# Spreading the key copies of a unit over three steps of ScalarE

**Trace summary.** The page is one execution under the profiler, slowest core; times in us unless marked ns, Lnnn a source line. Parts: engine busy times, 40 slices in busy tenths (PEclk is TensorE's granted clock), DMA queues, the critical chain, the costliest instruction groups (busy, mean ns, idle before and its releaser), DMA issues.

```text
span 594.7 us, 9805 instructions
## 1 busy us (share of the span) xinstructions
PE 571.9 (96%) x2921; PEld 472.0 (79%) x2922; DVE 329.0 (55%) x823; ACT 261.0 (44%) x565; POOL 185.7 (31%) x196
## 2 busy tenths in 40 slices
PE   5899999899999999999999999999999999999996
PEld 3788888788888888888787888888787877878784
DVE  5766677769436551222356478854847547483700
ACT  4787877972245542112335554343333233231500
POOL 4552225104250002000004133215647575453311
PEclk9999999999999999999999999999999999999998
DMA  8975668523368642111166413413112111100100
GB/s 188 182 204 135 152 153 254 181 87 124 122 117 251 227 150 90 53 36 53 39 193 197 142 53 107 123 36 107 35 36 72 33 40 35 36 1 0 72 35 35
DMA packets 80875, 62.23 MB, mean 105 GB/s; under 512 B 46768, under 2 KB 65600, under 8 KB 80832
## 3 DMA queue, kind: packets, MB, share of 16 engines
q1 hardware_dynamic: 71664, 44.62, 27.9%
q10 hardware_dynamic: 6176, 8.67, 4.6%
q0 software_dynamic: 2992, 8.42, 3.8%
HBM read 49.62 MB, written 12.07 MB: 104 GB/s over the span
## 4 chain that ended last, share of the span: by engine, by line
PE 82%; ACT 5%; DVE 5%; DMA 3%; issue 3%; SPq 1%; ACTq 0%; POOLq 0%; POOL 0%; DVEq 0%
PE ps L1022 6%; PE ps L1024 6%; PE ps L1023 6%; PE ps L961 5%; PE ps L962 5%; PE ps L963 5%; PE ps L816 4%; PE ps L858 4%; PE ps L818 4%; PE ps L860 4%; PE ps L817 4%; PE ps L859 4%; PE ps L738 3%; PE ps L951 3%; PE ps L953 3%; PE ps L952 3%
## 5 line engine op out<-in xcount | busy, mean ns | idle before, releaser
L1022 PE MATMUL ps<-xops,wops 128*128 128x512 f32 x168 | 66.0, 393 | 3.8 <-ACT raw L1356 3.8
L1023 PE MATMUL ps<-xops,wops 128*128 128x512 f32 x168 | 65.4, 389 | 0.0
L1024 PE MATMUL ps<-xops,wops 128*128 128x512 f32 x168 | 65.4, 389 | 0.0
L597 POOL TENSOR_TENSOR x2in<-x2in,sorted__53 128x512 f32<-128x512 f32 x12 | 13.4, 1119 | 135.4 <-DMA x2in<-y_sorted 134.7
L1097 ACT ACTIVATE pr<-sm,smin 128x184 f32<-128x184 f32 x96 | 42.3, 444 | 7.4 <-DVE smin L1459 6.8
L858 PE MATMUL ps<-wx,hT 128*128 (+1 forms) x112 | 44.9, 401 | 0.7 <-DVE hT L1580 0.7
L816 PE MATMUL ps<-wx,xT 128*128 (+1 forms) x112 | 45.4, 405 | 0.0
L818 PE MATMUL ps<-wx,xT 128*128 (+1 forms) x112 | 43.9, 392 | 0.0
L860 PE MATMUL ps<-wx,hT 128*128 (+1 forms) x112 | 43.9, 392 | 0.0
L817 PE MATMUL ps<-wx,xT 128*128 (+1 forms) x112 | 43.8, 391 | 0.0
L859 PE MATMUL ps<-wx,hT 128*128 (+1 forms) x112 | 43.8, 391 | 0.0
(11 more groups left out here) (277 smaller groups left out, 1413.4 us busy)
## 6 DMA issues: line engine op xcount, KB each, us to landing
raw<-in_moe_w_dram SPq DMA_DIRECT2D x24, 512.0 KB, 5.4
xin<-x_in_slots ACTq DMA_DIRECT2D x16, 256.0 KB, 2.7
y_sorted<-ysb ACTq DMA_DIRECT2D x14, 256.0 KB, 2.0
vm<-in_v_dram SPq DMA_DIRECT2D x16, 192.0 KB, 3.8
raw<-in_moe_w_gate_dram SPq DMA_DIRECT2D x12, 256.0 KB, 3.1
raw<-in_moe_w_val_dram SPq DMA_DIRECT2D x12, 256.0 KB, 3.3
raw<-in_moe_w_out_dram SPq DMA_DIRECT2D x12, 256.0 KB, 3.8
x2in<-y_sorted SPq DMA_DIRECT2D x12, 256.0 KB, 3.5
```

The costliest lines, as they stand in the source:

```text
L1022: mm(o, wh, xh, start=(fresh and kk == 0), stop=False, skip_group_check=True)
L1023: mm(o, wh, xl, start=False, stop=False, skip_group_check=True)
L1024: last = mm(o, wl, xh, start=False, stop=(ends and kk == 1), skip_group_check=True)
```

**Old kernel.**

| what | value |
|---|---|
| time, median of 3 runs | 599.68 us (598.64 to 600.15) |
| the profiled execution's own time | 596.56 us |
| its span | 594.7 us |
| TensorE matmul busy | 571.9 us (96%) |
| VectorE busy | 329.0 us (55%) |
| ScalarE busy | 261.0 us (44%) |
| share of TensorE in the chain that ended last | 82% |
| share of ScalarE in that chain | 5% |
| granted TensorE clock, mean | 0.997 |

**Task.**

```python
# q, k, v: batch 2, 8 heads, 768 positions, 64 elements
k_sum = k.reshape(B, H, nb, block, D).max(axis=3)        # blocks of 32 keys
v_sum = v.reshape(B, H, nb, block, D).mean(axis=3)
scores_l = scale * np.matmul(q, k.transpose(0, 1, 3, 2))
mask_l = np.abs(pos[:, None] - pos[None, :]) < 16
scores_s = scale * np.einsum('bhsd,bhnd->bhsn', q, k_sum) + np.log(block)
scores_all = np.concatenate([np.where(mask_l, scores_l, -1e9), scores_s], axis=-1)
a = np.exp(scores_all - max); a = a / sum
attn = np.matmul(a, np.concatenate([v, v_sum], axis=2))
...                                                      # then 8 experts, then silu(x@g)*(x@val)@out
```

**Change tried.** Piece 3, the second large copy, is issued after step 5 instead of after step 4. Pieces 0 and 1 stay after step 3 and piece 2 after step 4. What waits for them is not changed.

```diff
                 if unit + 1 < NSTEP // TQ:
-                    for piece in {3: (0, 1), 4: (2, 3)}.get(t, ()):
+                    for piece in {3: (0, 1), 4: (2,), 5: (3,)}.get(t, ()):
                         copy_k(unit + 1, (unit + 1) % 2, piece)
```

**After the run.** Change in run time: -0.37%.

| what | before | changed |
|---|---|---|
| time, median of 22 runs each | 599.35 us | 597.59 us |
| ratio to before, 95% interval | | 0.9963 (0.9946 to 0.998) |
| the profiled execution's own time | 596.56 us | 597.13 us |
| its span | 594.7 us | 595.3 us |
| ScalarE in the chain that ended last | 5% | 2% |

The ratio stands for 2.2 us less (0.0037 x 599.35), against a forecast of 2.1 us less. The two profiled executions do not show this: the span after is 0.6 us longer. So the gain has to be read in the stage that was changed. First the page of the changed kernel: span, busy times, and the chain that ended last, by engine.

What follows compares the result with a forecast made beforehand. TensorE was taken to bound the attention, except at one wait for ScalarE in each unit. The terms 5 x 0.28 + 0.35 + 0.4 = 2.15 us less gave 597.6 us, range 596.2 to 599.3 us.

Steps and rivals of the forecast that it cites:

- A middle handover wins its whole wait: Plain handover between attention units: TensorE's idle 0.30 us before step 5's first multiplication goes; booked as 5 x 0.28 us.
- The moved copy is just in time: Turning of the next queries: moved key copy ends at 52.42, turning wants to start at 52.57; nothing or 0.05 us off.
- strongest way to the other side: Turning of queries catches the later piece in each unit: loss about 2 us, 601.7 us; slower by over 0.3%: chance 0.04.
- The first handover: First of seven handovers: TensorE moves by 0.69 us, but turning of queries then waits; some 0.35 us left.
- The forecast's limit: In the first handover the turning of queries waits for the moved piece until about 25.35, leaving some 0.35 us.
- The last handover: Last of seven handovers: ScalarE has weight copies as well and no slack; 0.4 us expected.
- most of the gain would last behind the attention: Behind the attention TensorE stays the bound, so most of the 2.15 us should last.

**Why the prediction was right.**

**The main cause.** At the end of each unit of the attention TensorE waited for ScalarE's copy of step 5's turned probabilities, and that copy stood behind two large key copies of 0.69 us each. With one of them moved behind it, four of the five middle handovers took 13.20 us each instead of 13.55 us, and the fifth, which has extra work, 13.93 instead of 14.28 us; three profiles agree to 0.01 us. That is 1.76 us of the 2.2 us that 22 runs each showed (599.35 to 597.59 us, ratio 0.9963, interval 0.9946 to 0.998). The forecast was 597.6 us. With the change made in the middle handovers alone the kernel was as fast (ratio 0.9934, 0.9901 to 0.9967); made in the first and the last alone it was not shown to be faster at all (0.9985, 0.9953 to 1.0017).

**That it is the place before the copy that counts, and not the spreading.** The forecast argued from what stands in front of that one copy of probabilities. Both large copies left in a row, but both behind it, gave the same 13.20 us and 0.9954. The large copies spread over two steps but both in front of it gave 13.56 us and 1.0012.

**A middle handover wins its whole wait, forecast 0.30 us, or 0.28 us after a price.** It was 0.35 us net, so this term was too small by 0.07 us, and its working was partly luck. The forecast took 0.30 us of idle time for a plain handover from a row of the fifth middle one, which is not plain. In a plain one the profile shows a blank of 0.15 us only, yet the first multiplication behind the copy (L692) started 0.31 us sooner once it had not to wait, as records without a wait between them overlap. A matmul that starts after a wait also takes longer to the next one: from the start of L692 to that of L772 it was 0.32 us before (51.71 to 52.03) and 0.22 us after (51.60 to 51.82). So 0.31 and 0.10 us were won. Some 0.06 us were lost at the turning of queries: from L772 to L677 it took 0.87 us in place of 0.84, and from L677 to the next multiplication 0.69 in place of 0.66. In the fifth one 0.46 and 0.11 us were won and 0.22 us lost.

**The moved copy is just in time, at a price of nothing or 0.05 us.** It ended at 52.60 us and the turning of queries that waits for it started at 52.69. With that copy all but removed, a plain handover took 13.15 us, 0.05 us less than with it moved; in the fifth middle handover the price was 0.17 us, more than forecast. One step later still it was far too late: 14.57 us for a plain handover and 2.06% on the whole (1.0206, 1.0175 to 1.0238). The forecast's strongest way to the other side, the turning of queries catching the moved copy, is thus real: it catches it in the changed kernel too, for 0.06 us in a plain handover, and for more than the gain one step later.

**The first handover, forecast 0.35 us.** Two pairs of profiles began alike: one gives 0.35 us (8.30 against 7.95; the new order was here in the kernel that also moves weight copies, but only behind step 36), the other 0.53 us (8.00 against 7.47). The forecast's limit, that the turning of queries waits for the moved copy, is there: it waited 0.31 us in one profile and 0.30 us in another. The size hangs on when the attention's work begins. The first profile of the changed kernel was 2.07 us behind the kernel before at step 5 and only 0.55 us at step 8, but a kernel with the old order in this handover that began as late took 6.63 us there, and the new order 6.48 us.

**The last handover, forecast 0.4 us.** It was nothing: this step of the forecast was wrong. The forecast said itself that ScalarE has no slack there, and still booked 0.4 us. The stretch is 0.49 us shorter up to step 43, and 0.50 us are lost in the nine steps behind it, so that with the old or the new order steps 38 to 52 take 31.84 to 31.87 us. There ScalarE also copies weights and is not idle again from the weight copy of step 39 on; its steps of 1.86 us run behind TensorE's of 1.95 us until the backlog is worked off. Moving the copy later in this queue moved no end behind it: the copy of probabilities behind the moved piece started at 110.25 us before and at 109.06 us after, 1.19 us earlier, which is how far the changed kernel was ahead before this handover (1.22 us). What counts there is ScalarE's work: with two half chunks of weights taken out of the last handover and put where it was idle, steps 38 to 43 took 11.74 instead of 12.89 us, and with the large copy all but removed in its old place steps 38 to 52 took 31.35 us.

**The sum.** Between the two profiles that began alike, step 52 came 2.28 us earlier: 0.53 + 1.76 + 0.49 - 0.50. The forecast's 2.15 us had the middle 0.36 us too small, the first 0.18 us too small and the last 0.4 us too large; that the total fits to 0.1 us is partly these errors cancelling. With the first handover at the other pair's 0.35 us the sum is 2.10 us. That most of the gain would last behind the attention is borne out by the ratios (0.9963, 0.9952, 0.9945), not by the spans, which differ by 3.6 us between two profiles of the same kernel.

**What to carry to other kernels.**

Where an engine works through a queue in order, ask of each piece which consumer waits for what stands behind it, and by when its own consumer needs it; a piece may move between those two times, and whether two long pieces stand in a row made no difference here. Where the engine was never idle, moving a piece later bought nothing that lasted (0.49 us won, 0.50 us lost); less work or work done earlier, in idle time, did. Read the idle time of the very place that is to be judged, and compare starts, as the blank between two records can be smaller than the wait. A gain of 0.35 us repeated five times is read to 0.01 us from the interval between two like instructions, when the span of one execution scatters by ten times as much.

**What the runs showed of the hardware.**

TensorE's clock fell to its lower level behind an idle stretch, and not every time. With the second large copy in the next step, TensorE stood idle for 1.75 us ahead of 42.45, and the granted clock of the next 2 us was 0.54 (half, the lower of 1.2 and 2.4 GHz); the six turns took 1.44 instead of 0.85 us. The same place a unit later, after 1.24 us idle, kept a clock of 1.00. The windows of that kernel: us, then busy time of TensorE, weight loads, VectorE, ScalarE and GpSimd, granted clock, share of DMA, GB/s.

```profile
42.40:44.40 2.00, 1.95 (x8) 1.70 (x9) 0.47 (x1) 0.00 (x0) 0.00 (x0) 0.54 0.04 9
...
57.00:60.50 3.50, 2.26 (x19) 1.87 (x17) 0.93 (x3) 1.56 (x6) 0.46 (x1) 1.00 0.13 29
```

The first profile of the changed kernel had the same at its start, before anything that was changed: TensorE waited 2.09 us for the second unit's keys, the clock was 0.56 from 16.8 to 20.7 us, and step 5 began 2.07 us later than in the kernel before; its timeline:

```profile
16.84 1.34 PE L684 MATMUL ps<-ident,kn 128*128 128x128 f32 x6 [2.09 <-DMA kn<-in_k_dram]
17.97 1.43 PE L738 MATMUL ps<-kT,qT 128*128 128x368 f32 x2
```

Yet with both large copies after step 5, 1.98 us of idle time at this same place were followed by turns of 0.87 us, at the full clock, while 1.50 us of waiting in the last handover of the kernel with the copies spread the other way were followed by a clock of 0.53. So the length of the idle stretch alone did not decide it. The Trainium skill, TensorE: Matmul & The Clock Gate, section "What's actually happening", says that a gate sets the clock by how busy the array has been recently, and names two rates, 1.2 and 2.4 GHz; the rates agree with the 0.54 and 1.00 here, and what sets the moment no run here shows.

ScalarE's copies out of PSUM took 0.16 us for 8 columns, 0.40 to 0.42 us for 320 and 0.67 to 0.69 us for 640, that is 0.84 us per 1,000 columns between the last two (0.27 / 320). The Trainium skill, ScalarE: Activation LUTs, section "What ACT_TABLE_LOAD costs", gives 0.833 ns per element and 186 ns fixed for an activation without pointer operands; the slope agrees, and the fixed part of these copies is nearer 0.15 us.
